# Gate products behind the turned pooled probabilities, the last pair and the last group of tokens in another order, and a wait on the sync engine

## The edit

On TensorE, the gate products of pair m - 1 are issued behind `turn_pooled` of pair m. In the last pair, the pooled values stand ahead of the local values of the second half. After the last pair, the turning of the last batch's logits stands between the two halves of the rows. In the last group of tokens, the products with w_out of the last four blocks are formed tile by tile: tiles 0 and 1 of all four, then tile 2. The wait for the stores of the output stands on the sync engine.

```diff
--- before.py
+++ after.py
@@ -471,6 +471,7 @@
             sp.wait_ge(x2T_full, KD * g)
             sp.wait_ge(tok_taken, g)
             load_group(g)
+        sp.wait_ge(rows_stored, 16 * GT * GROUPS)
 
 
     @block.gpsimd
@@ -666,7 +667,6 @@
             for par in range(2):
                 group(2 * i + par, par)
         scatter_rows(GROUPS - 1, 1)
-        pool.wait_ge(rows_stored, 16 * GT * GROUPS)
 
 
     @block.scalar
@@ -1259,10 +1259,12 @@
                     e = pe.transpose(tr[(2, 0)[kc]][0:GH, c * P:(c + 1) * P], pool_prob[par][:, c, kc * GH:(kc + 1) * GH], ident[:])
                 e.then_inc(pp_full, 1)
 
-        def local_values(m, par, k2):
+        def local_values(m, par, k2, last=False):
             pe.wait_ge(v_loaded[par], 64 * (k2 + 1))
             for t in range(NB):
                 h = t // FIRST
+                if last and t == FIRST:
+                    pooled_values(m, par)
                 if t == 0:
                     pe.wait_ge(turned_dve, 2 * m + 1)
                 elif t == LB:
@@ -1307,6 +1309,9 @@
             if last:
                 gate_logits(m, j)
             for h in range(2):
+                if last and h == 1:
+                    pe.wait_ge(lg_done, 1)
+                    turn_logits(B - 1)
                 pe.wait_ge(xo_evac, 2 * m + h + 1)
                 if ahead:
                     pe.wait_ge(tp_evac, 3 * m + 10 + h)
@@ -1320,8 +1325,6 @@
                     t = HT * h + i
                     e = pe.transpose(tr[h][0:TQ, i * P:(i + 1) * P], x_cols[:, t * TQ:(t + 1) * TQ], ident[:])
                 e.then_inc(rows_full, 1)
-            if not last:
-                gate_logits(m, j)
 
         def pair(m, i, half_batches, ahead=True):
             if ahead:
@@ -1334,12 +1337,15 @@
                     turn_logits(b)
             turn_rows(m - 1, i - 1, ahead=ahead)
             turn_pooled(m, i % 2, True)
+            gate_logits(m - 1, i - 1)
             if ahead:
                 for h in range(2):
                     local_scores(m + 2, i % 2, h)
                 pooled_scores(m + 2, i % 2)
-            local_values(m, i % 2, half_batches + i // 2)
-            pooled_values(m, i % 2)
+            last = isinstance(m, int) and m == N_PAIRS - 1
+            local_values(m, i % 2, half_batches + i // 2, last)
+            if not last:
+                pooled_values(m, i % 2)
 
         def first_pair():
             turn_qk(0, 0, 0)
@@ -1367,8 +1373,6 @@
         for i in range(1, 4):
             pair(4 * (B - 1) + i, i, 2 * (B - 1), i < 2)
         turn_rows(N_PAIRS - 1, PAIRS - 1, True)
-        pe.wait_ge(lg_done, 1)
-        turn_logits(B - 1)
 
 
         pe.wait_ge(tables_const, 14)
@@ -1512,7 +1516,7 @@
                 if f < KFF:
                     hidden2(g, par, f)
                     hidden2(g, par, f + 1)
-                if f >= 2 and not (last and f >= KFF):
+                if f >= 2 and not (last and f >= KFF - 2):
                     rows(g, f - 2)
                     rows(g, f - 1)
                 if not last and 8 <= f < 8 + 2 * KD:
@@ -1523,10 +1527,10 @@
             group(2 * i + 1, 1, False)
             group(2 * i + 2, 0, False)
         group(GROUPS - 1, 1, True)
-        rows(GROUPS - 1, KFF - 2, (0, 1))
-        rows(GROUPS - 1, KFF - 1, (0,))
-        rows(GROUPS - 1, KFF - 2, (2,))
-        rows(GROUPS - 1, KFF - 1, (1, 2))
+        for f in range(KFF - 4, KFF):
+            rows(GROUPS - 1, f, (0, 1))
+        for f in range(KFF - 4, KFF):
+            rows(GROUPS - 1, f, (2,))
 
 
 _INS = ["q", "k", "v", "moe_w_gate", "moe_w1", "moe_w2", "moe2_w_in", "moe2_w_out"]
```

## The computation

```python
def reference(q, k, v, w_gate, w1, w2, w_in, w_out):      # B, H, S, D = 4, 8, 576, 64
    # attention over q, k, v pooled four to one (144 positions), repeated four times,
    # plus attention of each position over its neighbours |i - j| < 4
    x = out_up + out_local                                # (B, H, S, D)
    x = x.transpose(0, 2, 1, 3).reshape(2304, 512)
    logits = x @ w_gate                                   # 8 experts
    expert_idx = argmax(logits, axis=1)
    gate_w = softmax(logits)[expert_idx]
    y = gate_w * (maximum(x @ w1[e], 0) @ w2[e])          # e = expert_idx, 512 -> 1024 -> 512
    h = y @ w_in                                          # 512 -> 2048
    g = where(h >= 1, h, where(h <= -1, 0, (h + 1)**2 / 4))
    return g @ w_out                                      # 2048 -> 512
```

## Where the time went without the edit

| | before |
|---|---|
| median of 3 runs, us | 847.65 (845.5 to 848.95) |
| the profiled execution, us | 846.69 |
| its span in the trace, us | 844.8 |
| PE busy | 809.7 (96%) |
| PEld busy | 702.7 (83%) |
| DVE busy | 409.6 (48%) |
| ACT busy | 303.5 (36%) |
| POOL busy | 455.1 (54%) |
| chain that ended last | PE 89%, DVE 6%, issue 2%, ACT 1%, POOL 1% |

### One profiled run, no edit

How to read it: one execution, slowest core, us unless ns; L and a number is a source line. 1 busy time by engine, 2 the same in 40 slices (tenths; PEclk the granted TensorE clock), 3 DMA queues, 4 the chain that set the end, 5 groups by cost and what they waited for, 6 DMA issues and landing times.

```text
span 844.8 us, 17516 instructions
## 1 busy us (share of the span) xinstructions
PE 809.7 (96%) x5514; PEld 702.7 (83%) x5515; DVE 409.6 (48%) x765; ACT 303.5 (36%) x661; POOL 455.1 (54%) x481
## 2 busy tenths in 40 slices
PE   6999997699999999999999999999999999999995
PEld 5888885578888888888789898989889989898985
DVE  4898997654655465465352332333333333243221
ACT  4677674022433223422233232223223223223221
POOL 6999996398888667866554223114214123213222
PEclk9999998699999999999999999999999999999998
DMA  7889983477775456644440002002002001000000
GB/s 173 222 204 222 226 215 93 109 223 213 211 217 177 141 149 202 197 160 149 127 151 26 1 1 76 1 0 76 1 1 75 0 0 57 18 0 26 12 1 38
DMA packets 108455, 88.51 MB, mean 105 GB/s; under 512 B 66368, under 2 KB 80192, under 8 KB 108416
## 3 DMA queue, kind: packets, MB, share of 16 engines
q10 hardware_dynamic: 23040, 41.95, 16.4%
q1 hardware_dynamic: 81936, 34.67, 15.8%
q0 software_dynamic: 3440, 11.38, 4.0%
HBM read 72.87 MB, written 15.10 MB: 104 GB/s over the span
## 4 chain that ended last, share of the span: by engine, by line
PE 89%; DVE 6%; issue 2%; ACT 1%; POOL 1%; DMA 0%; SPq 0%; DVEq 0%; ACTq 0%; POOLq 0%
PE tp L1395 13%; PE tp L1397 12%; PE tp L1396 12%; PE pt L1397 5%; PE pt L1396 5%; PE pt L1395 5%; PE xo L1395 5%; PE xo L1397 5%; PE xo L1396 5%; PE sc L1396 3%; PE sc L1397 3%; PE sc L1395 3%; PE pt L1439 2%; PE sc L1217 2%; PE xo L1277 1%
## 5 line engine op out<-in xcount | busy, mean ns | idle before, releaser
L647 POOL TENSOR_TENSOR act_s<-act_f,act_s 128x384 fp32r<-128x384 f32 x96 | 97.5, 1019 | 278.8 <-ACT act_s L859 278.7
L524 POOL TENSOR_TENSOR wts<-stage,wts 128x512 fp32r<-128x512 f32 x144 | 185.2, 1307 | 63.7 <-ACT wts L736 62.3
L736 ACT CAST wts<-stage 128x512 fp32r<-128x512 f32 x144 | 88.8, 621 | 195.0 <-DMA stage<-in_moe_w 91.6
L857 ACT ACTIVATE clamped<-clamped,mhalf 128x384 f32<-128x384 f32 x96 | 59.2, 617 | 199.1 <-DVE clamped L1163 199.1
L1395 PE MATMUL tp<-x2T,wts 128*128 128x384 f32 x384 | 130.7, 340 | 0.0
L1397 PE MATMUL tp<-x2T,wts 128*128 128x384 f32 x384 | 128.9, 336 | 0.0
L1396 PE MATMUL tp<-x2T,wts 128*128 128x384 f32 x384 | 128.7, 335 | 0.0
L1163 DVE TENSOR_SCALAR clamped<-tp 128x384 f32<-128x384 f32 x96 | 53.5, 558 | 149.4 <-PE tp L1397 149.4
L1167 DVE SCALAR_TENSOR_TENSOR act_f<-tp,clamped 128x384 f32<-128x384 f32 x96 | 53.5, 557 | 66.3 <-ACT clamped L857 66.3
L1397 PE MATMUL pt<-wts,act_s 128*128 128x512 f32 x192 | 75.3, 392 | 0.0
L1396 PE MATMUL pt<-wts,act_s 128*128 128x512 f32 x192 | 75.1, 391 | 0.0
(11 more groups left out here) (207 smaller groups left out, 1470.2 us busy)
## 6 DMA issues: line engine op xcount, KB each, us to landing
stage<-in_moe_w ACTq DMA_DIRECT2D x128, 256.0 KB, 3.1
y_rows<-xg SPq DMA_DIRECT2D x21, 260.0 KB, 3.3
x<-y_rows SPq DMA_DIRECT2D x6, 780.0 KB, 4.3
qn<-in_q SPq DMA_DIRECT2D x32, 144.0 KB, 4.2
kn<-in_k SPq DMA_DIRECT2D x32, 144.0 KB, 4.4
v<-in_v SPq DMA_DIRECT2D x16, 288.0 KB
x_nat<-xb SPq DMA_DIRECT2D x16, 288.0 KB, 3.7
stage<-in_moe_w_in ACTq DMA_DIRECT2D x16, 256.0 KB, 2.9
```

The costliest lines, as they stand in the source:

```text
L524: pool.tensor_tensor(wts[:, par, 1, cols], stage[:, n % STG, :], wts[:, par, 0, cols], ALU.subtract).then_inc(lo_done, 1)
L647: pool.tensor_tensor(act_s[f % 4][:, 1, :], act_f[f % 4][:], act_s[f % 4][:, 0, :], ALU.subtract).then_inc(act_lo, 1)
L736: act.copy(wts[:, par, 0, n * CH:(n + 1) * CH], stage[:, n % STG, :]).then_inc(hi_done, 1)
L857: act.activation(clamped[f % 2][:], clamped[f % 2][:], ACT.Square, bias=mhalf[:], scale=0.5).then_inc(square_done, 1)
```

## Timing with the edit

The edit hardly moved the run time (-0.42%).

The changed kernel took 843.96 us (median of 10 runs, 842.26 to 845.29) against 847.42 us before (10 runs, 845.5 to 849.49). The ratio is 0.9958, with a 95% interval of 0.9946 to 0.9971: faster by 0.4%, about 3.5 us.

The account below looks back on a forecast made before the run. It took GpSimd, without an idle row, to bound the steady pairs, then the last logits' chain and busy TensorE. Gains of 1.1 + 0.6 + 0.2 = 1.9 us turn 847.65 into 845.8 us, between 843.2 and 848.2.

Parts of the forecast that it names:

- the term priced at 0.2 us: At the kernel's end: moving the wait for the output's stores to the sync engine is worth perhaps 0.2 us.
- The looped pairs give nothing: Steady attention pairs: GpSimd has no idle row, moved gate products only use up VectorE's slack, so no gain.
- the prediction's way to slower: Looped pairs: logits miss VectorE's slot, rpden GpSimd's opening; thirteen pairs lose 0.3 us each, 849.7 us; over 0.5% slower: 0.03.
- the argument that a slip vanishes: Looped pairs: even a 0.1 us slip of the logits should vanish in VectorE's next row of 1.63 us.
- The reading of the row itself: Looped pairs: VectorE's 1.63 us row for three elements is mostly a wait for an opening of GpSimd.
- The end of attention: Last pair and last logits: together 1.1 us gained on the chain through routing to the first expert tile.
- the second and third at 0.5 together: Last pair: turned probabilities 0.46 us earlier, pooled products ahead of the local values' second half; about 0.5 us.
- the fourth at 0.65: After the last pair: last logits' turning, behind three row transposes instead of six, starts near 143.45, not 144.10.
- The order of the last products: Last token group: tiles 0 and 1 finished earlier let the third scatter go at 837.56, not 838.17; 0.6 us.
- TensorE, busy from there on, carries the shift to the end: From the first expert tile on: TensorE stays busy, so the 1.1 us won at attention's end reaches the kernel's end.

## Review

### Why the prediction was right, and where it was not

The prediction said 845.8 us, within 0.5% of before and slightly faster, from three gains: 1.1 us at the end of attention, 0.6 us from the order of the last products, 0.2 us from the moved wait. The time was 843.96 us, inside the range and within 0.5%, but almost twice as far from before as forecast (3.5 us against 1.9).

**The main cause was the term priced at 0.2 us.** The last act of the program is to wait until the output's stores have landed, and this wait was moved from GpSimd to the sync engine. It is worth 1.8 us by the traces, about half of the gain. From the start of the last scatter to the end of the span the kernel before takes 6.6 us and the changed one 4.8. With the kernel before changed in this wait alone the stretch was 4.8 us and the time fell by 1.5 us (845.94 against 847.45); with the changed kernel's wait put back on GpSimd it was 6.7 us and only 1.2 us of the gain were left (846.27 us); with it on VectorE it was 4.8 us and the time 843.84. By time the wait is thus worth 1.5 us in one kernel and 2.3 in the other.

The traces show where it comes from. GpSimd is not slow to see the semaphore: about 0.5 us after the last byte it has left its wait, as the sync engine and VectorE have. It is slow to close its program. Its closing instruction, DRAIN, takes 3.58 us behind the wait, against 7 ns on the sync engine and 17 ns on VectorE. In the kernel before it cannot begin until the stores have landed: 841.0 to 844.6 us. In the changed kernel it runs while they are under way and ends at 841.1 us, 3.6 us behind the last scatter. The 1.8 us are the time from the last scatter's end (839.14 us) to the end of the wait (840.9 us) in the kernel before, which GpSimd no longer spends waiting. It is still GpSimd that closes last: the sync engine, done at 839.4, waits 1.9 us more. What the DRAIN spends its time on is open. The Trainium skill, "Runtime: NRT & Kernel Launch", section "The ~15µs preamble/postamble breakdown", lists a barrier behind the kernel that waits for all engines to be done. By that, the engine that ends last sets the end, and the traces agree: in each of them the span ends within 0.3 us of the end of GpSimd's DRAIN, and the bytes of the last store stop moving 4.4 us ahead of the end with the wait on GpSimd and 2.6 us with it elsewhere. What the prediction missed was in the trace of before: 4.4 us after the last byte, 3.58 of them this one instruction, which no step of it tried to explain.

**"The looped pairs give nothing" was wrong: they cost 0.57 us.** The prediction saw that moving the gate products behind the turned probabilities used up all of VectorE's slack, and argued that a slip would vanish in the next row, which it read as a wait for GpSimd. It looked at VectorE, but the cost is TensorE's. The rows of the second pair and of the last but one start at 27.55 and 130.75 before, and at 27.52 and 131.32 after: 13 pairs at 7.985 us and not 7.94. This is not scatter between executions: the distance is 103.8 us in all three kernels with the move in every pair and 102.95 to 103.2 in all four without it, the one with the gate products put back alone among them (27.58 to 130.78).

TensorE runs end to end through a whole pair, as the chain of waits of the changed kernel shows (start us, us, what):

```profile
107.61 0.66 PE tp L1326 x6
...
109.08 0.46 PE xo L1297 x6
109.54 1.28 PE sc L1217 x36
...
115.58 0.66 PE tp L1326 x6
```

These are 7.97 us, against 7.94 for a pair before. The whole difference lies where the order changed. In the pair at 115 us TensorE takes 1.99 us from the row turns to the next scores before (114.92 to 116.91) and 2.01 after (115.42 to 117.43); from there to the next row turns it takes 5.95 us in both. The gate products used to fill the time in which ScalarE empties the two buffers for the turned pooled probabilities. In the kernel before:

```profile
115.12 0.47 ACT L710 COPY probT<-pt 72x384 f32<-72x384 f32 x1
...
116.13 0.52 PE L1259 MATMUL pt<-ident,pool_prob 128*72 128x128 f32 x3
```

TensorE's row starts 0.54 us behind the end of the copy. In the changed kernel it starts 0.05 us behind it (116.10 and 116.15), and so, to 0.01 us, in 12 of the 13 pairs; the kernel has TensorE wait for that copy. The second buffer's row likewise stands 0.06 us behind ScalarE's copy of the turned rows (116.47 and 116.53). In the first of them this costs most: the turned probabilities start 0.87 us behind the row turns and not 0.73, and this pair takes 8.10 us against 7.93. How the remaining 0.03 to 0.04 us to a pair divide between the two waits and the order itself was not measured apart.

That the logits miss VectorE's slot, that its reciprocals (`rpden`) are then late for GpSimd, and that the pair is longer for it, was the prediction's way to slower, at 0.3 us to a pair. The record does not bear it out as a cost. GpSimd has waits of 0.3 us for `rpden` in the kernel before as well as in the changed one, three and four of them, and TensorE's pairs are no longer there: 7.93 us from 99.06 to 106.99 across the wait at 103 us before, 7.96 from 115.42 to 123.38 across the one at 119 us after. VectorE's row of three elements took anything from 0.3 to 1.8 us in the looped pairs of these two kernels, with no pair the longer for it. So the argument that a slip vanishes held; what the prediction left out was TensorE's own sequence. The reading of the row itself stands: it takes 0.15 us at 18.83 in the kernel before, where GpSimd's two subtractions end 0.1 us into the row, and 1.63 and 1.57 us in the pair at 115 us, where GpSimd's work lies beside it. The Trainium skill, "Advanced Engine Details and Errata", section "VectorE Performance Modes", says that VectorE's second port to the on-chip memory is shared with GpSimd and that VectorE's instructions that use both ports and GpSimd's can block each other; the trace fits, since the row's end falls on the end of a GpSimd row to 0.03 us (119.53 and 119.50). That this row uses both ports no run here shows.

**The end of attention came out right, 1.19 us for 1.1, but by other terms.** The last logits were copied at 143.47 us and not at 144.66. The parts, each read from two kernels over the stretch where they differ in that one thing:

- the loop's cost, +0.57 us;
- in the last pair, the gate products behind the turned probabilities, so that ScalarE waits 0.26 us and not 0.84: -0.58 us (from the start of the last pair's row turns to the last gate products 4.86 us, and 5.44 with the gate products put back);
- in the last pair, the pooled values ahead of the second half of the local values: -0.20 us in these traces (5.44 us and 5.64 before), but not safely: before, TensorE waited 0.26 us there for the logits' addition on VectorE (row below), and the kernel before with the last wait alone changed, which has the same order, took 5.44 us too, without that wait;
- the last logits turned between the two halves of the rows: -0.44 us (from the last gate products' start to the logits' copy 2.07 us with the gate products put back, 2.51 before, both at the low clock, though not from the same moment; the kernel before with the last wait alone changed took 2.33, with its clock falling later);
- TensorE at 2.4 GHz for longer: -0.50 us (1.57 us for the same stretch in the changed kernel, which had the full clock through it, against 2.07).

```profile
139.57 0.55 PEld L1277 LDWEIGHTS xo<-probT,vw 72*64 72x64 f32 x16 [0.26 <-DVE lgT L936]
```

The prediction had the second and third at 0.5 together and the fourth at 0.65, and neither the first nor the last, which nearly cancel. No run shows that the change caused the last. Hence the total was right for a reason that is partly luck.

**The order of the last products gave what was said, 0.60 us.** From the start of the last product to the start of the last scatter are 2.42 us before and 1.82 after (835.75 to 838.17, 834.71 to 836.53). It stays 2.42 in the kernel before with the sync engine's wait alone (837.06 to 839.48) and 1.82 with the wait back on GpSimd (835.28 to 837.10).

**"TensorE, busy from there on, carries the shift to the end" held only within two microseconds.** The first expert product came 1.43 us earlier and the last product of all 1.04 us. From the first expert product to the last of all the profiled executions took 670.7 us (before), 671.1 (after), 671.0 (the sync engine's wait alone), 671.7 (wait back on GpSimd), 672.5 (wait on VectorE), 671.2 (gate products put back) and 672.7 us (gate products moved in the last pair alone), though the code of that stretch differs in nothing but the order of the last products. So the place of the gate products cannot be told by time. Moved in the last pair alone, they brought the last logits 0.3 us earlier than in the changed kernel, and the time was 843.82 against 843.96 us; put back in every pair they brought them 0.58 us later, and it was 843.77. What makes that stretch differ was not looked into.

### What to carry to other kernels

Look at what stands behind the last row of a trace: here 4.4 us passed after the last byte had moved, and giving the last wait for stores to the sync engine or VectorE and not to GpSimd took 1.8 us of them away, at least as much as all reordering together. An engine that is slow to close its program should have nothing to wait for at the end. In a loop, first find the engine that sets the pace and look at what stood between its instruction and the buffer it needs: here the moved products had covered ScalarE's copies, and their move cost 0.045 us to a pair, while the waits of VectorE and GpSimd beside it cost nothing that the traces show. A total that comes out right is not yet an explanation; a term should be checked against a kernel that differs in that term alone.

### What the runs showed of the hardware

- With the last wait of the program on GpSimd, 4.4 us passed from the last transfer of the last store to the end of the span (two kernels); with it on the sync engine or on VectorE, 2.6 us (five kernels).
- The DRAIN that closes an engine's program took 3.58 us on GpSimd behind its last wait (two kernels), 7 ns on the sync engine and 17 ns on VectorE behind the same wait. With no wait in front, GpSimd's ended 3.6 us behind the end of its last scatter.
- TensorE's granted clock fell from 2.4 to 1.2 GHz at a moment that differed from kernel to kernel by up to 5.4 us at nearly the same work. It fell near 142.4 us in the kernel before, 143.6 in that kernel with the sync engine's wait alone, 144.1 in the changed one, 147.4 and 145.0 in it with the wait back on GpSimd and on VectorE, 142.0 with the gate products put back, and 142.6 with them moved in the last pair alone. Ahead of it TensorE had been busy nearly without a break from 26 to 130 us (103 of 104 us), then less so, and idle for 1.1 to 1.5 us in front of the last gate products. A fall ahead of the last gate products and row turns costs 0.5 us until the last logits. What sets the moment is open.
